# One PSUM bank for attention's scores, turned probabilities and outputs, and three banks for the FFN's h

## The edit

h gets three banks instead of two; the bank of turned probabilities goes, and the home block turns its probabilities in the bank of scores and outputs. Within a tile the chunk s uses bank s % 3, the last chunk (15) bank 1. The wait ahead of a first product is for the chunk that used the same bank before: 3 chunks back, but 4 at s = 0 and s = 2, and 2 at s = 1 and s = 15. The first tile's third first product waits no more for a bank.

```diff
+H_BANKS = 3
+
+def h_bank(s):
+    return 1 if s == CHUNKS - 1 else s % H_BANKS
+
+def h_before(s):
+    return {0: 4, 1: 2, 2: 4, CHUNKS - 1: 2}.get(s, H_BANKS)
...
-        h_ps = psum("h_ps", [P, 2, 512])
+        h_ps = psum("h_ps", [P, H_BANKS, 512])
         y_ps = psum("y_ps", [P, 4, 512])
         so_ps = psum("so_ps", [P, 512])
-        pt_ps = psum("pt_ps", [P, 512])
...
         home = place(att_in[:, 0:D], att_in[:, D:3 * D], att_in[:, 3 * D:4 * D], prob[:, :], pt_bd[:, :],
-                     so_ps[:, :], pt_ps[:, :], 0)
+                     so_ps[:, :], so_ps[:, :], 0)
...
                 if free and layer == 0:
-                    pe.wait_ge(h_read, c - 1)
+                    pe.wait_ge(h_read, c + 1 - h_before(s))
                 elif free:
-                    pe.wait_ge(g_made, c - 1)
-                bank = h_ps[:, s % 2, 0:TOK]
+                    pe.wait_ge(g_made, c + 1 - h_before(s))
+                bank = h_ps[:, h_bank(s), 0:TOK]
...
             for s in range(LEAD):
-                first_product(0, s, x_at(0), 0, check_w=True, free=(s >= 2))
+                first_product(0, s, x_at(0), 0, check_w=True, free=False)
...
-                act.activation(u_sb[:, b, :], h_ps[:, b, 0:TOK], ACT.Exp).then_inc(u_made, 1)
-                act.copy(h_sb[:, b, :], h_ps[:, b, 0:TOK]).then_inc(h_read, 1)
+                act.activation(u_sb[:, b, :], h_ps[:, h_bank(s), 0:TOK], ACT.Exp).then_inc(u_made, 1)
+                act.copy(h_sb[:, b, :], h_ps[:, h_bank(s), 0:TOK]).then_inc(h_read, 1)
```

More of the change, by code:

```diff
@@ L677, in gate_2a @@
                 dve.wait_ge(g_split, c - 1)
-                dve.tensor_scalar(u_sb[:, b, :], h_ps[:, b, 0:TOK], -1.0, 1.0,
+                dve.tensor_scalar(u_sb[:, b, :], h_ps[:, h_bank(s), 0:TOK], -1.0, 1.0,
                                   ALU.max, ALU.min).then_inc(clip_made, 1)
@@ L684, in gate_2b @@
                 dve.wait_ge(square_made, c + 1 - CHUNKS * TILES)
-                dve.tensor_tensor(h_sb[:, b, :], h_ps[:, b, 0:TOK], u_sb[:, b, :], ALU.max).then_inc(g_made, 1)
+                dve.tensor_tensor(h_sb[:, b, :], h_ps[:, h_bank(s), 0:TOK], u_sb[:, b, :], ALU.max).then_inc(g_made, 1)
             def rest_of_g(T, s):
```

## What the kernel has to compute

```python
scores = scale * np.matmul(q_c, k_c.transpose(0, 1, 2, 4, 3))
scores = scores - np.max(scores, axis=-1, keepdims=True)
attn = np.exp(scores)
attn = attn / (np.sum(attn, axis=-1, keepdims=True) + 1e-09)
x = np.matmul(attn, v_c)                       # to [2304, 512]
# layer 1
h = x @ w_in
sp = np.where(h > 20.0, h, np.log1p(np.exp(np.minimum(h, 20.0))))
x = (h * np.tanh(sp)) @ w_out
# layer 2
h = x @ w2_in
g = np.where(h >= 1, h, np.where(h <= -1, 0.0, (h + 1) ** 2 / 4.0))
out = g @ w2_out
```

## The kernel as it stood

| what | value |
|---|---|
| device time, median of 3 | 941.6 us |
| the profiled execution: its own time, its span | 942.26 us, 940.5 us |
| TensorE matmul busy | 887.3 us, 94% of the span |
| TensorE weight load busy | 826.4 us, 88% |
| VectorE busy | 655.8 us, 70% |
| ScalarE busy | 437.0 us, 46% |
| GpSimd busy | 84.7 us, 9% |
| chain that ended last | TensorE 69%, VectorE 24%, ScalarE 4% |
| mean granted TensorE clock | 0.975 |

### Profiler output for the unedited kernel

The page is one execution under the profiler, slowest core; times in us unless marked ns, Lnnn a source line. Parts: engine busy times, 40 slices in busy tenths (PEclk is TensorE's granted clock), DMA queues, the critical chain, the costliest instruction groups (busy, mean ns, idle before and its releaser), DMA issues.

```text
span 940.5 us, 13929 instructions
## 1 busy us (share of the span) xinstructions
PE 887.3 (94%) x5010; PEld 826.4 (88%) x5010; DVE 655.8 (70%) x1185; ACT 437.0 (46%) x829; POOL 84.7 (9%) x45
## 2 busy tenths in 40 slices
PE   6778899999999999999887799999999999999998
PEld 5677799999999999999876799899899998999997
DVE  6799989999998998999888854444434444344343
ACT  3555556666666566666554542323323332332322
POOL 4434300000000000000233430000000000000000
PEclk8898999999999999999988999999999999999999
DMA  7323102111111111121122210001000001000000
GB/s 212 111 80 123 56 12 68 36 34 56 36 42 56 33 33 45 56 78 46 66 68 90 101 56 34 34 0 33 33 0 33 33 0 33 33 0 0 34 1 33
DMA packets 28382, 45.48 MB, mean 48 GB/s; under 512 B 2497, under 2 KB 11713, under 8 KB 28353
## 3 DMA queue, kind: packets, MB, share of 16 engines
q1 hardware_dynamic: 27392, 44.44, 14.7%
q10 hardware_dynamic: 960, 0.66, 0.4%
HBM read 35.65 MB, written 9.44 MB: 48 GB/s over the span
## 4 chain that ended last, share of the span: by engine, by line
PE 69%; DVE 24%; ACT 4%; issue 1%; DMA 1%; ACTq 0%; DVEq 0%
PE y_ps L354 33%; PE h_ps L329 11%; PE h_ps L331 11%; PE h_ps L330 11%; DVE gate_sb L666 6%; DVE gate_sb L655 3%; DVE gate_sb L663 3%; DVE gate_sb L670 2%; DVE gate_sb L662 2%; DVE gate_sb L653 2%; ACT gate_sb L486 2%; ACT gate_sb L488 1%; PE so_ps L278 1%; PE so_ps L307 1%; DVE g_lo L691 1%
## 5 line engine op out<-in xcount | busy, mean ns | idle before, releaser
L329 PE MATMUL h_ps<-x_hi,w_hi 128*128 (+1 forms) x768 | 258.8, 337 | 4.6 <-DVE gate_sb L670 3.7
L331 PE MATMUL h_ps<-x_hi,w_lo 128*128 (+1 forms) x768 | 258.5, 337 | 0.0
L330 PE MATMUL h_ps<-x_lo,w_hi 128*128 (+1 forms) x768 | 258.0, 336 | 0.0
L678 DVE TENSOR_SCALAR gate_sb<-h_ps 128x384 f32<-128x384 f32 x96 | 53.5, 558 | 203.4 <-PE h_ps L331 203.4
L503 ACT CAST g_hi<-gate_sb 128x384 fp32r<-128x384 f32 x192 | 99.0, 515 | 165.3 <-DVE gate_sb L670 91.4
L354 PE MATMUL y_ps<-g_hi,w_hi 128*128 128x384 f32 x384 | 141.5, 369 | 24.5 <-DVE g_lo L691 23.9
L329 PEld LDWEIGHTS h_ps<-x_hi,w_hi 128*128 128x128 f32 x768 | 145.2, 189 | 9.7 <-issue 4.5
L330 PEld LDWEIGHTS h_ps<-x_lo,w_hi 128*128 128x128 f32 x768 | 144.9, 189 | 4.1
L494 ACT ACTIVATE gate_sb<-gate_sb,half 128x384 f32<-128x384 f32 x96 | 59.2, 617 | 191.9 <-DVE gate_sb L678 191.9
L331 PEld LDWEIGHTS h_ps<-x_hi,w_lo 128*128 128x128 f32 x768 | 144.7, 188 | 0.0
L354 PE MATMUL y_ps<-g_lo,w_hi 128*128 128x384 f32 x384 | 134.7, 351 | 0.0
(11 more groups left out here) (94 smaller groups left out, 996.2 us busy)
## 6 DMA issues: line engine op xcount, KB each, us to landing
w_raw<-w_in SPq DMA_DIRECT2D x32, 256.0 KB, 2.7
w_raw<-w_out SPq DMA_DIRECT2D x32, 256.0 KB, 3.0
scratch<-y_sb SPq DMA_DIRECT2D x6, 768.0 KB, 3.3
att_in<-scratch SPq DMA_DIRECT2D x6, 768.0 KB, 4.3
att_in<-q_blocks SPq DMA_DIRECT2D x16, 256.0 KB, 2.8
att_in<-v_blocks SPq DMA_DIRECT2D x16, 256.0 KB, 2.7
att_in<-k_blocks SPq DMA_DIRECT2D x31, 128.0 KB, 3.0
out<-y_sb SPq DMA_DIRECT2D x5, 768.0 KB, 3.5
```

The lines of the kernel that those rows point to most:

```text
L329: pe.matmul(bank, a_hi, b_hi, start=(k == 0), stop=False)
L330: pe.matmul(bank, a_hi, b_lo, start=False, stop=False)
L331: mm = pe.matmul(bank, a_lo, b_hi, start=False, stop=(k == KD - 1))
L678: dve.tensor_scalar(u_sb[:, b, :], h_ps[:, b, 0:TOK], -1.0, 1.0, ALU.max, ALU.min).then_inc(clip_made, 1)
```

## On the chip

About level: a run takes 0.17% more time than it did.

The kernel after takes 942.99 us (median of 20 runs, 940.68 to 944.72), the kernel before 941.07 us beside it (20 runs, 940.29 to 942.03): ratio 1.0017, 95% interval 1.001 to 1.0024. It is slower, by 1.6 us by the ratio (the two medians are 1.9 us apart). That is a small effect, but larger than what the measurement leaves open.

What follows compares the result with a forecast made beforehand. It took TensorE as busy at full clock in the steady stretches and VectorE as setting the time at the turn. A local gain of 1 us was waited away, sum 0: 941.6 us, range 940.2 to 943.2.

Steps and rivals of the forecast that it cites:

- no difference that matters: Whole kernel: time stays within 0.2% of the kernel before, chance 0.84; faster by more 0.07, slower by more 0.09.
- the steady state: 140 to 240 and 600 to 700 us: TensorE already busy 99.85 of 100 us or all, so nothing to gain.
- the shared bank: Home block: one bank for scores, turned probabilities and outputs adds no wait, since its steps already follow one another.
- the waits for g_lo: Whole trace: TensorE's waits for VectorE's low part of g, 23.9 us, are left by the change.
- the wait ahead of chunk 0's product: Turn of the layers: this 1.66 us wait before 528.77 us goes; 1 us gained locally.
- the one ahead of chunk 1's: Turn of the layers: product still waits for VectorE, starts at 535.24 us as before; the microsecond is waited away.
- the sum: Whole kernel: the local gain of 1 us is lost again in the next wait, net change 0.
- the strongest way to slower: Before 535.24 us: idle time grows from 2.06 to about 3 us, half clock follows; slower by over 0.2%, chance 0.09.
- a shifted spell: Half-clock spell moved by the change: could as well save the time of one spell as cost it.
- The price of one spell: Spell like 524.4 to 526.9 us: nine matmuls took 2.50 us, full clock saves at most half; two spells give 944.1 us.

## Afterwards

### Why the forecast of no change was wrong, by 1.6 us

The forecast was 941.6 us and no difference that matters; the kernel after took 942.99 us, the kernel before 941.07 beside it. The cause: the change let the product that makes h of layer 2's chunk 0 run one wait earlier, which lengthened TensorE's idle time ahead of that of chunk 1 from 2.06 to 2.85 us; the granted clock then fell to 0.50 (1.2 GHz) from 535.8 to 539.2 us, right where TensorE becomes the bound, and the product there took 3.65 us instead of 2.36 until VectorE could read it. Across the turn of the layers, from the start of the last g_lo (VectorE's low part of g) of layer 1 to that of layer 2's chunk 4, the kernel took 20.71 us instead of 19.12; outside it nothing was lost. It came with the order alone: with two banks, and only that product let go early, the time was 943.45 us, ratio 1.0022 (1.0011 to 1.0034). With all three banks and the old wait it was 941.21 us, ratio 0.9999 (0.999 to 1.0008). With the kernel after and nine idle matmuls put into the idle time it was 941.35 us, ratio 1.0001 (0.9992 to 1.001).

- **That the steady state would not move** was right: from 140 to 240 us TensorE was busy for 99.85 of 100 us before and after, and from g_lo of layer 2's chunk 4 to the last g_lo of all 379.01 us passed in both.
- **That the shared bank would cost nothing** was right: sharing alone gave ratio 1.0003 (0.9994 to 1.0012).
- **That the waits for g_lo would stay as they were** was not: they went from 13 with 23.9 us to 16 with 32.8 us in the profiled executions. Only the one of 2.06 us at the turn bears on the result, by splitting TensorE's idle time anew; before the turn the marks of the two traces stay within 0.5 us of each other.
- **That the wait ahead of chunk 0's product would go, and the one ahead of chunk 1's would stay and eat the gain** was right to 0.1 us: the product of chunk 1 started at 535.14 us, against 535.24 before, because VectorE sets that moment.
- **That the sum was therefore 0** ("The microsecond is waited away there; VectorE sets that time. The sum is 0.") was the step that failed. It took the moment at which TensorE may start as the whole account, and the speed at which it then runs as given. The growth of the idle time to about 3 us was foreseen and its consequence named, as the strongest way to slower, but it was kept out of the sum and given a small chance, on the reasoning that a shifted spell could as well save time. No trace shows such a saving: in the stretch that VectorE bounds, the spells cost nothing that could be saved. With the old wait put back, half clock from 527.8 to 531.2 us left the turn at 19.12 us. Only a spell behind the last wait counts, and the change moved idle time there.
- **The price of one spell** was also too low: at most 1.25 us was taken from nine matmuls that took 2.50 us at half clock. The spell behind the wait lasted 3.4 us and cost 1.59 us in one execution of the kernel after, and 1.33 us in another.
- **That the time still fell between 940.2 and 943.2 us**, the range given, owes something to luck: its middle, 941.6 us, came from three executions, 0.5 us above the median of twenty, and the loss was not in the sum.

Half clock stood behind this wait in all three traces with 2.83 to 2.86 us of idle time there (two of the kernel after, one with two banks and the same order), and in none of the three where it was 2.06 us or less (0.47 with the old wait put back, 2.04 with the shared bank alone, 2.06 in the kernel before). That is no rule of length: one wait earlier, ahead of the product of chunk 0, 2.83 us were followed by full clock in the trace with the shared bank alone and 2.86 us by half clock in the one with the old wait put back. So the runs show that the idle time in front of that product brings the loss, and that filling it takes the loss away; they do not show what else decides whether the clock falls. On what makes the clock fall, the Trainium skill (TensorE: Matmul & The Clock Gate, "What's actually happening") says that the array's clock is gated by how busy it has been lately, with two levels only; the traces agree, with 1.00 and 0.50 in the stretches shown. What stays open is how often the spell comes in unprofiled executions. The kernel after ranges over 4.0 us (940.68 to 944.72), and 4 of its 20 runs lie within the 1.7 us over which the kernel before ranges in as many (940.29 to 942.03). In later jobs the kernel before ranged over 2.9 us in 29 runs and 3.2 us in 33. Part of any spread arises early: at the last g_lo of layer 1 two traces of the kernel after, unchanged, are 1.58 us apart, 0.60 of it at the very first g_lo and 1.36 by the sixteenth.

The wait that mattered was itself looser than it had to be. The first products (those that make h) at the turn waited for g, the activated h, of a chunk of layer 1, though their bank is free once ScalarE has copied h. With these waits turned into waits for the copy (for the first two products with two banks, for all three with three), two banks took 940.55 us (ratio 0.9991, 0.9982 to 1.0) and three banks 940.64 us (0.9992, 0.9983 to 1.0001). Both are below the kernel after (942.77 us in the same job); against the kernel before the gain of 0.98 us is plain in the turn of the trace and at the edge of what the times resolve.

### What to carry to other kernels

Where TensorE waits on another engine and then becomes the bound itself, ask not only when its next matmul may start but how long it has been idle by then: work let go early ahead of a wait that stays can merely move idle time up against that wait, and here a product started on time and took 1.3 us longer. Either let all the work behind the stubborn wait go too, so that TensorE's idle time gets shorter, or leave the order alone. When the question is worth under 0.2%, compare the times between two fixed marks in the traces (here the g_lo starts, 19.12 against 20.71 us) beside the medians: the stretch between them is free of the scatter that arises before it.

### What was not expected of the hardware

A lower mean clock can go with a shorter execution: 0.975 in the profiled one before (942.26 us), 0.986 in that after (943.76 us). The granted clock was lower before from 0 to 94 us (0.87 against 0.93) and from 500 to 536 us (0.90 against 1.00), and from the first g_lo to the last one of layer 1 it took 495.24 us against 495.62, so no loss by it is seen there; only from 536 to 560 us was it lower after (0.93 against 1.00), and there the time was lost. And why VectorE is the bound ahead of the turn at all: its gate instruction on L678 of the kernel after takes 0.56 us in the steady part and 2.69 us while GpSimd splits weights (instructions in order of time, kernel after):

```profile
151.48 0.56 DVE L678 SCALAR_TENSOR_TENSOR gate_sb<-gate_sb 128x384 f32<-128x384 f32 x1
...
531.63 2.35 POOL L806 TENSOR_TENSOR w_lo<-w_raw,w_hi 128x1024 fp32r<-128x1024 f32 x1 [4.10 <-ACT w_hi L473]
531.71 2.69 DVE L678 SCALAR_TENSOR_TENSOR gate_sb<-gate_sb 128x384 f32<-128x384 f32 x1
```

It ends 0.42 us after GpSimd's instruction does. The Trainium skill (SBUF — State Buffer, "SBUF: two separate sides") describes a port pair shared by the two engines: where VectorE's instruction has two SBUF inputs and GpSimd's reads SBUF, the one that starts first holds the pair for its whole instruction and the other waits. These rows agree: GpSimd's starts 0.08 us ahead, and VectorE's takes 2.1 us longer than in the steady part. No run here took GpSimd's work away, so that this is the cause is read from the trace, not tested.
